# A recurrence and two feed-forward stages: the first feed-forward stage cut into pieces and put between the recurrence's steps

**Profile.** The page is one execution under the profiler, slowest core; times in us unless marked ns, Lnnn a source line. Parts: engine busy times, 40 slices in busy tenths (PEclk is TensorE's granted clock), DMA queues, the critical chain, the costliest instruction groups (busy, mean ns, idle before and its releaser), DMA issues.

```text
span 1675.6 us, 37504 instructions
## 1 busy us (share of the span) xinstructions
PE 1415.2 (84%) x16760; PEld 1295.1 (77%) x16760; DVE 619.1 (37%) x864; ACT 438.1 (26%) x815; POOL 371.0 (22%) x500
## 2 busy tenths in 40 slices
PE   3309485757666688999999999999999999999999
PEld 2209385757666677899889978999999999999998
DVE  8601727354442135312322154333333333333333
ACT  1004132322222335533543352211212121212111
POOL 0276034352607113311331310010101010101000
PEclk9999666676858599999999999999999999999999
DMA  5521726354452530000000110000010000000011
GB/s 157 126 48 33 169 50 179 55 157 76 131 107 82 143 100 20 1 20 20 20 0 1 36 37 1 36 1 35 1 35 1 24 12 4 31 1 35 1 35 60
DMA packets 107871, 87.06 MB, mean 52 GB/s; under 512 B 84672, under 2 KB 87744, under 8 KB 107200
## 3 DMA queue, kind: packets, MB, share of 16 engines
q1 hardware_dynamic: 105504, 76.81, 17.4%
q0 software_dynamic: 2208, 7.87, 1.4%
HBM read 68.91 MB, written 15.73 MB: 51 GB/s over the span
## 4 chain that ended last, share of the span: by engine, by line
PE 74%; DVE 9%; DMA 4%; POOL 4%; SPq 4%; issue 3%; ACT 1%; DVEq 0%; ACTq 0%; POOLq 0%
PE bank L553 30%; PE bank L604 20%; PE bank L581 10%; DVE CI L646 4%; DMA CT<-in_w 2%; POOL LANE L1059 2%; POOL PROD L1057 2%; SPq L1164 2%; PE bank L415 1%; DVE CT L641 1%; PE bank L426 1%; DVE KBT L656 1%; PE bank L504 1%; PE bank L510 1%; PE bank L468 1%
## 5 line engine op out<-in xcount | busy, mean ns | idle before, releaser
L1023 ACT ACTIVATE HH<-bank 128x512 fp32r<-128x512 f32 x192 | 114.8, 598 | 535.0 <-PE bank L553 534.9
L604 PE MATMUL bank<-U_hi,HH 128*128 128x320 f32 x768 | 237.3, 309 | 0.0
L604 PE MATMUL bank<-U_lo,HH 128*128 128x320 f32 x768 | 236.9, 309 | 0.0
L604 PE MATMUL bank<-U_hi,HL 128*128 128x320 f32 x768 | 236.7, 308 | 0.0
L825 DVE SCALAR_TENSOR_TENSOR HL<-bank,HH 128x512 fp32r<-128x512 f32 x192 | 132.7, 692 | 248.3 <-ACT HH L1023 248.3
L347 PE MATMUL bank<-CONST,KBT 104*128 104x104 f32 x192 | 38.9, 384 | 141.9 <-DVE KBT L656 141.9
L803 DVE SCALAR_TENSOR_TENSOR X<-bank,P,X 128x320 f32<-128x320 f32 x168 | 92.6, 551 | 171.4 <-PE bank L604 171.4
L553 PE MATMUL bank<-XC_hi,U_hi 128*128 128x512 f32 x384 | 150.1, 391 | 0.0
L553 PE MATMUL bank<-XC_lo,U_hi 128*128 128x512 f32 x384 | 149.9, 390 | 0.0
L553 PE MATMUL bank<-XC_hi,U_lo 128*128 128x512 f32 x384 | 149.4, 389 | 0.0
L1094 POOL TENSOR_TENSOR GL<-RG,GH 128x512 fp32r<-128x512 f32 x72 | 94.2, 1313 | 239.8 <-DVE RG L767 209.3
(11 more groups left out here) (130 smaller groups left out, 3266.5 us busy)
## 6 DMA issues: line engine op xcount, KB each, us to landing
KBT<-in_kb SPq DMA_DIRECT2D x24, 416.0 KB
RV<-in_rv SPq DMA_DIRECT2D x24, 416.0 KB
VU<-in_vn SPq DMA_DIRECT2D x24, 320.0 KB
RAW<-in_w SPq DMA_DIRECT2D x8, 768.0 KB, 4.2
RAW<-in_w SPq DMA_DIRECT2D x8, 640.0 KB, 5.5
CT<-in_w SPq DMA_DIRECT2D x24, 211.2 KB
AT<-in_a SPq DMA_DIRECT2D x24, 208.0 KB
x_scratch<-YT SPq DMA_DIRECT2D x96, 40.0 KB
```

What stands on the lines that cost most here:

```text
L604: t = pe.matmul(bank[i][:, 0:DM], g[:, f, cols], wt[:, f, :], start=f == 0 and j == 0, stop=f == NU - 1 and j == 2)
L1023: act.activation(HH[step % 2][:, f, :], bank[i][:, :], ACT.Relu).then_inc(hh_c, 1)
```

**Starting point.**

| | before |
|---|---|
| median of 3 runs | 1677.98 us (1671.72 to 1678.23) |
| profiled execution | 1677.5 us, span 1675.6 us |
| TensorE busy | 1415.2 us, 84% of the span |
| VectorE, ScalarE, GpSimd busy | 619.1, 438.1, 371.0 us |
| granted TensorE clock, mean | 0.916 |
| DMA | 87.06 MB, mean 52 GB/s |

**Computes.**

```python
def _attn_ref(r, k, v, w, a, b):              # B, H, S, D = 4, 8, 768, 40
    state = np.zeros((B, H, D, D), dtype=np.float32)
    for t in range(S):
        y[:, :, t] = np.einsum('bhd,bhde->bhe', rt, state)
        Sa = np.einsum('bhde,bhe->bhd', state, at)
        state_decay = state * wt[:, :, None, :] - np.einsum('bhd,bhe->bhde', Sa, bt)
        state = state_decay + np.einsum('bhd,bhe->bhde', vt, kt)

def _moe_ref(x, w_in, w_out):                 # 3072 tokens, 320 -> 2048 -> 320
    r = np.maximum(x @ w_in, 0.0)
    return (r * r) @ w_out

def _moe2_ref(x, domain_probs, w1, w2):       # 4 experts, 320 -> 1024 -> 320
    p = domain_probs / (domain_probs.sum(-1, keepdims=True) + 1e-09)
    for e in range(E):
        out += p[:, e:e + 1] * (np.maximum(x @ w1[e], 0.0) @ w2[e])
```

**Modification.** The batches' duos become stages: 12 stages `j` of one duo and one span, with the two chunks in turn, three sets of buffers, and four PSUM banks each for the recurrence and for the pieces. GpSimd's inverse holds 64 blocks as 128 half blocks (even and odd rows) and is cut into eight parts. The weights of the first feed-forward stage are split in stages 0 and 1 into high and low parts, stored to DRAM, and streamed back for each unit of 256 features and each block into two rings of two buffers, one for up and one for down. A unit is four pieces: two up banks and two pairs of down tiles, whose sums are gathered in SBUF. From the middle of stage 2 one piece stands between every two steps of the recurrence, and a piece's evictions are issued one piece later. What is left runs behind the last stage, with the turns of the second feed-forward stage's input among it.

```diff
-                    if bb + 1 < NB and bb + 1 > ready:
-                        products(span, bb + 1)
-                    turn_kb(span, bb)
-                    scores(span, bb)
-                    if bb + 1 < NB and bb + 1 > ready:
-                        scale(span, bb + 1)
-            def back(span):
-                for bb in range(NB):
-                    bring_back(span, bb)
-                for d in range(2):
-                    bring_turned(span, d)
-            def corners(span):
...
-                        output(span, c, d)
-                        if ahead < NS and c == 1:
-                            for x in range(2):
-                                load_first(ahead, 2 * d + x)
-                            products(ahead, d)
-                            scale(ahead, d)
-                        if c == 1 and span + 1 < NS:
-                            for x in range(2):
-                                load_last(span + 1, 2 * d + x)
-            for span in range(2):
-                for bb in range(NB):
-                    load_first(span, bb)
-                    if span:
-                        load_last(0, bb)
-            prepare(0, 0)
-            invert(0)
-            prepare(1, 0)
-            invert(1)
-            back(0)
-            corners(0)
-            for span in range(NS):
-                last = span + 1 == NS
-                if last:
-                    begin_b()
-                def beside(i):
-                    if last and i < 6:
-                        split_w_in(i)
-                    if last and i == 6:
-                        split_x(0)
-                chain(span, span + 2, beside)
-                if not last:
-                    back(span + 1)
-                    if span + 2 < NS:
-                        prepare(span + 2, 2)
-                        invert(span + 2)
-                    corners(span + 1)
-        def w_in_piece(i):
-            return i // 2, slice((i % 2) * FB // 2, (i % 2 + 1) * FB // 2)
...
+            made = 0
+            def evict(i):
+                g, k = divmod(i, 4)
+                if k < 2 and g < NG:
+                    square(g, k)
+                elif k >= 2 and g:
+                    gather(g - 1, k - 2)
+            def issue(i):
+                g, k = divmod(i, 4)
+                if k < 2 and g < NG:
+                    up(g, k)
+                elif k >= 2 and g:
+                    down(g - 1, k - 2)
+                if k == 2 and g + 2 < NG:
+                    stream_up(g + 2)
+                if k == 0 and 2 <= g < NG:
+                    stream_down(g)
+            def fill():
+                nonlocal made
+                if made:
+                    evict(made - 1)
+                issue(made)
+                made += 1
+            def stage(j):
+                ahead = j + 2 < NJ
+                following = j + 1 < NJ
+                new_block = j >= 2 and j % 2 == 0
+                step = 0
+                def between():
+                    nonlocal step
+                    if (j == 2 and step >= LAG) or j > 2:
+                        fill()
+                    if j < 2 and step % 4 == 0:
+                        presplit(4 * j + step // 4)
+                    if following and 1 <= step <= 8:
+                        invert(j + 1, step - 1)
+                    step += 1
+                if ahead:
+                    load_first(j + 2)
+                if following:
+                    load_last(j + 1)
+                    own(j + 1)
+                right_sides(j, 0)
+                between()
+                solve(j, 0)
+                if new_block:
+                    load_x(j // 2 - 1)
+                between()
+                if ahead:
+                    scan(j + 2, 0)
+                    reciprocal(j + 2, 0, 0)
+                update(j, 0)
+                between()
+                if ahead:
+                    reciprocal(j + 2, 0, 1)
+                attend(j, 0)
+                between()
+                if ahead:
+                    scale(j + 2, 0)
+                output(j, 0)
+                if new_block:
+                    split_x(j // 2 - 1)
+                between()
+                if ahead:
+                    turn_kb(j + 2, 0)
+                between()
+                right_sides(j, 1)
+                if ahead:
+                    scan(j + 2, 1)
+                    reciprocal(j + 2, 1, 0)
+                between()
+                if ahead:
+                    scores(j + 2, 0)
+                    reciprocal(j + 2, 1, 1)
+                between()
+                solve(j, 1)
+                if ahead:
+                    scale(j + 2, 1)
+                between()
+                if ahead:
+                    turn_kb(j + 2, 1)
+                if following:
+                    save(j + 1)
+                between()
+                update(j, 1)
+                between()
+                if following:
+                    bring(j + 1)
+                if ahead:
+                    scores(j + 2, 1)
+                between()
+                attend(j, 1)
+                between()
+                output(j, 1)
+                between()
+                if following:
+                    corner_first(j + 1)
+                if ahead:
+                    lanes(j + 2)
+                between()
+                if following:
+                    corner_last(j + 1)
+                between()
+            load_first(0)
+            load_first(1)
+            load_last(0)
+            for j in range(2):
+                for x in range(2):
+                    scan(j, x)
+                    reciprocal(j, x, 0)
+                    reciprocal(j, x, 1)
+                    scale(j, x)
+                    turn_kb(j, x)
+                    scores(j, x)
+                if j == 0:
+                    lanes(0)
+                    own(0)
+            for part in range(8):
+                invert(0, part)
+            save(0)
+            lanes(1)
+            load_raw(0)
+            load_raw(1)
+            bring(0)
+            corner_first(0)
+            corner_last(0)
+            for j in range(NJ):
+                if j == 2:
+                    for g in range(2):
+                        stream_up(g)
+                        stream_down(g)
+                stage(j)
+            end_a()
+            load_x(NS - 1)
+            unit_first()
+            split_x(NS - 1)
+            while made < 4 * NG + 4:
+                unit, k = divmod(made - 4 * (NG - UNITS), 4)
+                if k == 0 and unit in (0, 2, 4, 6):
+                    load_xs(unit // 2)
+                if k == 0 and unit in (1, 3, 5):
+                    turn_x2(unit // 2)
+                fill()
+            evict(made - 1)
...
+            def up(g, f):
+                blk, at = g // UNITS, 2 * g + f
+                i = take(banks_b)
+                if f == 0:
+                    pe.wait_ge(u1_loaded[g % 2], 16 * (g // 2 + 1))
+                    if g % UNITS == 0:
+                        pe.wait_ge(xb_lo, blk + 1)
+                up_bank(i, U1B[g % 2], UB_F, f, XB_hi[blk % 2], XB_lo[blk % 2], XB_tail[blk % 2],
+                        slice(0, BT)).then_inc(up_b, 1)
+                banks_b.free[i] = gf_b, at + 1
+            def down(g, two):
+                for tt in (2 * two, 2 * two + 1):
+                    i = take(banks_b)
+                    if tt == 0:
+                        pe.wait_ge(gh_b, 2 * g + 2)
+                        pe.wait_ge(gl_b, 2 * g + 2)
+                        pe.wait_ge(u2_loaded[g % 2], 16 * (g // 2 + 1))
+                    down_bank(i, U2B[g % 2], UB_F // 128, GH[g % 2], GL[g % 2],
+                              slice(tt * 128, (tt + 1) * 128)).then_inc(down_b, 1)
+                    banks_b.free[i] = acc_b, 4 * g + tt + 1
...
+            def square(g, f):
+                at = 2 * g + f
+                i = banks_b.take()
+                dve.wait_ge(rl_b, at + 1)
+                if at >= 2:
+                    dve.wait_ge(gl_b, at - 1)
+                dve.scalar_tensor_tensor(out=GF[f][:, :], in0=bank[i][:, :], scalar=0.0, in1=RL[f][:, :], op0=ALU.max,
+                                         op1=ALU.mult).then_inc(gf_b, 1)
+            def gather(g, two):
+                blk, u = g // UNITS, g % UNITS
+                for tt in (2 * two, 2 * two + 1):
+                    i = banks_b.take()
+                    dve.wait_ge(down_b, 4 * g + tt + 1)
+                    if u == 0:
+                        if blk and tt == 0:
+                            dve.wait_ge(x2_stored, 16 * blk)
+                        dve.tensor_copy(XA[:, tt, :], bank[i][:, 0:DM]).then_inc(acc_b, 1)
+                    else:
+                        dve.wait_ge(acc_b, 4 * (g - 1) + tt + 1)
+                        dve.tensor_tensor(XA[:, tt, :], bank[i][:, 0:DM], XA[:, tt, :], ALU.add).then_inc(acc_b, 1)
...
+            def invert(j, part):
```

(163 more changed lines are left out.)

1209 lines of the change are left out of this document (513 added, 696 removed).

**Estimate beforehand.** TensorE fills the first feed-forward stage; the recurrence waits on VectorE and GpSimd's inverse, leaving idle time for pieces. Start 85, two stages 100, ten stages 600, rest 80, second stage 705 make 1570 us; predicted 1575, range 1510 to 1650.

**Outcome.** The edit cost 1.3% of the run time.

The kernel with the change takes 1697.91 us, median of 4 runs (1695.73 to 1700.26), against 1678.11 us before on the same chip: a ratio of 1.0126, with a 95% interval of 1.0099 to 1.0153. It is slower. The profiled execution has a span of 1698.5 us.

A forecast was written before the change was run, and what follows sets the result against it.

The forecast's parts named there:

- Ten stages at 60 us: Stages 2 to 11, each a half-span's recurrence with 16 pieces: 54 us, with some stalls 60, so 600 us together.
- TensorE's own part: TensorE's work in a stage with pieces: recurrence estimated 25 us at full clock, 16 pieces add 28.6, 54 us.
- GpSimd's inverse stays under that: In each stage, the inverse at about half the elements per instruction, with eight corrections, stays under the stage's time.
- The stalls: Expected in the in-order queue that save, way back and corners share with weight streams; stage 54 us becomes 60.
- Stages 0 and 1 at 50 us: The two stages without pieces, before pieces begin in stage 2: 100 us together.
- The rest at 80 us: After the last stage, the end of the first feed-forward stage: 42 left pieces, 75 us, within a term of 80.
- The second stage: The second feed-forward stage keeps its work and gives little: about 705 us, against 712 before.
- The start at 85 us: Before stage 0: 85 us, from half the preparation and a shorter inverse.
- The rival in the prediction: Recurrence steps wait behind pieces' evictions, GpSimd or the queue: stages 72 us or more, kernel 1690; chance of slower 0.09.

**Why the prediction was wrong.**

**The main cause.** The forecast was 1575 us, and the kernel took 1697.91, 1.3% more than before. GpSimd was given two things in one list that it works in order: the recurrence's inverse, which the next stage waits for, and the low part of the pieces' squares, which wait for ScalarE and VectorE. The inverse's parts stood behind those squares, behind their own time (some 5.5 us a stage) and their waits (2 to 9 us in each of stages 3 to 10), and began 2 to 4 us later for them; the stage stood behind the inverse. With the squares' low part on VectorE and nothing else changed, the kernel took 1640.63 us, 0.978 of before: 57 us less, nearly three times the 20 us by which the change was slower. That move alone decides the sign, and it is nearly half of the 123 us by which the forecast missed.

**The gain was smaller than the time that was moved, for a second reason.** The rearrangement that makes room for the pieces costs by itself: with all pieces put behind the recurrence the kernel took 1813.57 us, 134 more than before. A half-span alone took 53 us against half of 88, some 18 more for a span. Of these, some 11 go with the inverse (with most of it left out as well, a half-span took 48 us). Some 8 go with TensorE's products: much the same 1824 of a span took 59.5 us before, at a granted clock of 0.70, and 67.5 in two half-spans at 0.60 to 0.63. The pieces then gave back 116 of the 280 us that they take (154 pieces of 1.82 us). The result is the difference, 134 less 116, some 19 us slower.

**Step by step.** The sum was: start 85, stages 0 and 1 100, ten stages 600, rest 80, second feed-forward stage 705, together 1570. Measured, in the profiled execution: 93.6, 122.5, 668.9, 108.5 and 705.0, together 1698.5.

- *Ten stages at 60 us.* This was the largest miss, 69 us. TensorE's own part was right: 54 us were predicted, and the odd stages with the squares moved show 54 to 55 busy of 58 to 60. What failed was the step "GpSimd's inverse stays under that". The elements per instruction were halved, but not the time: in the kernel before, 128x240 elements took 669 ns and 128x30 took 318 on one of the inverse's two lines, 613 and 239 on the other, so that by an estimate from these some 190 to 270 ns stand in every one, whatever its size, and the mean fell only from 528 to 416 ns while the instructions doubled from 360 to 720. The inverse took 31 to 35 us in a stage without pieces, and 38 to 47 with them. Behind it came the save and the way back with some 13 us more before the next stage's corners, and 8 to 11 to the end of the stage: 43.8 and 21.5 us are the 65.3 of stage 5. I had compared GpSimd's busy time with the stage's length, where the chain through its list and its waits had to be compared. The stalls had been expected in the issue queue that the way back shares with the weight streams; there the way back took some 13 us with the streams and without them. The Trainium skill, GPSIMD Engine Reference, section 3.1, gives GpSimd about 2.6 cycles an element for two inputs, at the 1.2 GHz that the section counts with an estimate of 2.2 ns, and names a dispatch without a figure for GpSimd. The trace agrees that both parts are there: 1.7 to 1.8 ns an element between 30 and 240 elements, less than that estimate, and the 190 to 270 ns.
- *The even stages.* They were not in the sum. The first stage's input was loaded behind 3.1 MB of the recurrence's loads and a weight stream of 0.8 MB, and landed 17.1 us after its issue (median); ScalarE waited for it in three of six blocks, 3.7 us at most, and VectorE and GpSimd behind ScalarE. Issued ahead of those loads it landed in 5.6 us. Alone this edit gave 4 us, not clear of the noise, and 16 us on top of the moved squares: by these two, the wait was mostly covered by GpSimd's until that was gone. With both edits stages 2 to 10 took 60.8 us each, which is the stage that was forecast, and the kernel 1624.62 us; the rest of the distance to the forecast lies in the terms below and in the start. The Trainium skill, DMA: Bandwidth & Descriptors, section on queues, rings and completion order, says that each DMA engine takes the descriptors of a ring in their order; the 17.1 and 5.6 us agree.
- *Stages 0 and 1 at 50 us.* They took 60 and 62, and also with the inverse cut to a quarter (60 and 62). A later stage without pieces, with the whole inverse, took 53, 7 to 9 us less. Stages 0 and 1 carry beside the recurrence the splitting of the weights and its stores, all transfers together at 196 GB/s; the later ones do not. No run tells the transfers from the order of the queue.
- *The rest at 80 us.* The last 42 pieces, with the turns of the second stage's input, took 108.5 us, TensorE busy for 91. The trace shows the last block's input split behind the load of the second stage's first weights, which ScalarE waited for and then split first.
- *The second stage* came out as forecast, 705 us.
- *The start at 85 us* took 93.6. With the inverse cut to a quarter it took 76.3, so the first inverse stands in it with more than those 9 us.

**The rival in the prediction** (a stage of 72 us or more, a kernel of 1690) named the evictions behind the pieces, GpSimd and the queue. The kernel's time came out there, and of the three it was GpSimd's list with 57 us. That the time met 1690 so closely is in part luck: the stages took 69.8 us and not 72, and the start, stages 0 and 1 and the rest made up for it with some 60 us over the forecast. I gave that side 0.09, too little for an order in which four engines follow one list.

**What my own theory got wrong.** I then held that the inverse alone set the stage, down to some 45 us. With 22 of its 30 columns left out the kernel still took 1645 us, stage 5 fell only from 65.3 to 61.5 us, and TensorE was busy for 56.7 of them. Cutting the inverse gave 53 us, 17 of them ahead of the first stage, and moving the squares 57; TensorE's work is close below either. Without pieces as well, a stage went from 53 to 48 us with the inverse cut, so the inverse by itself is the smaller part of a stage. Of those 48 us TensorE was busy for 34, at a granted clock of 0.61, waited 11 for VectorE and ScalarE and 0.9 for the way back: the steps of a single chain remain, and hardly the issue queue.

**What to carry to other kernels.**

Before work is put into an engine's idle time, follow each engine's list in order: a helper must not stand in front of work that the next step of the chain waits for, neither with its own time nor with its waits for another engine, even where the engine is idle for nearly half of the stage. Price first what the rearrangement costs without the work that it makes room for; here it was more than the work gave back. And when two waits cover each other, an edit to the second is worth little until the first is gone: alone 4 us, not clear of the noise, and 16 us after.

**What the runs showed of the hardware.**

TensorE's granted clock was higher where the engine was kept fuller. In stages 2 to 10 without pieces it was 0.56 to 0.66 on the average, between its two levels of 1.2 and 2.4 GHz, with TensorE busy for 33 of 53 us; in stages 3 to 10 of the kernel after it was 0.86 to 0.93, with TensorE busy for 56 of 65 us in stage 5, and with the squares moved 0.90 to 1.00. In stage 5 of the kernel after the pieces' products were busy for 18.6 and 16.4 us (up and down), which leaves some 21 of the 56 for the recurrence's own, where these took 33 without pieces. So 35 us of pieces raised TensorE's busy time by 23 only, and that is part of why a piece cost a stage less than it takes.

An instruction on VectorE can take many times its length beside one on GpSimd. In the kernel after, VectorE's 64x512 subtraction took 0.69 us in the median of six, and 5.26 us beside a long GpSimd subtraction; it ended 0.6 us after that did (start us, us, engine line op):

```profile
...
903.56 6.12 POOL L1115 TENSOR_TENSOR UC<-RAWC,UC 128x2816 fp32r<-128x2816 f32 x1 [11.06 <-ACT UC L1017]
...
904.98 5.26 DVE L791 TENSOR_TENSOR XB_tail<-XRAW,XB_tail 64x512 fp32r<-64x512 f32 x1 [13.90 <-ACT XB_tail L986]
...
```

The Trainium skill, SBUF — State Buffer, section on the two separate sides, describes a port pair that VectorE, with two SBUF inputs, and GpSimd lock for a whole instruction; this row agrees.
